# Transposes placed between the value products, half of the second weights split later, head 0 split on three engines

**Profiler page.** The page is one execution under the profiler, slowest core; times in us unless marked ns, Lnnn a source line. Parts: engine busy times, 40 slices in busy tenths (PEclk is TensorE's granted clock), DMA queues, the critical chain, the costliest instruction groups (busy, mean ns, idle before and its releaser), DMA issues.

```text
span 1058.5 us, 19764 instructions
## 1 busy us (share of the span) xinstructions
PE 1031.0 (97%) x6776; PEld 903.4 (85%) x6776; DVE 730.9 (69%) x1513; ACT 497.4 (47%) x977; POOL 449.0 (42%) x473
## 2 busy tenths in 40 slices
PE   6899999999899999999999999999999999999998
PEld 5688888878789888988998898889889888898987
DVE  5677777784785787687678668857656765866543
ACT  5688888873433453444444336435233333432321
POOL 7799999961363324243232233233322243323000
PEclk9999999999999999999999999999999999999999
DMA  7766666645223132212312532432331332132141
GB/s 234 252 180 176 173 176 173 175 135 155 93 78 101 40 111 90 80 61 80 120 60 80 189 110 100 127 123 70 100 120 62 118 102 98 61 109 91 61 139 40
DMA packets 117860, 122.90 MB, mean 116 GB/s; under 512 B 44000, under 2 KB 84960, under 8 KB 117792
## 3 DMA queue, kind: packets, MB, share of 16 engines
q1 hardware_dynamic: 117792, 121.99, 37.4%
HBM read 103.01 MB, written 18.95 MB: 115 GB/s over the span
## 4 chain that ended last, share of the span: by engine, by line
PE 91%; DVE 4%; DMA 2%; ACT 1%; issue 1%; POOL 1%; SPq 0%; DVEq 0%; POOLq 0%; ACTq 0%
PE ps_up L708 10%; PE ps_up L709 10%; PE ps_up L710 10%; PE ps_acc L755 7%; PE ps_acc L754 7%; PE ps_acc L756 7%; PE ps_s L755 5%; PE ps_s L754 5%; PE ps_s L756 5%; PE ps_s L613 4%; PE ps_up L624 3%; PE ps_x L647 2%; PE ps_x L646 2%; PE ps_x L645 2%; PE ps_up L691 2%; PE ps_acc L613 2%
## 5 line engine op out<-in xcount | busy, mean ns | idle before, releaser
L708 PE MATMUL ps_up<-z,w 128*128 128x256 f32 x896 | 255.9, 286 | 4.6 <-DVE z L1166 3.7
L709 PE MATMUL ps_up<-z,w 128*128 128x256 f32 x896 | 254.6, 284 | 0.0
L710 PE MATMUL ps_up<-z,w 128*128 128x256 f32 x896 | 254.5, 284 | 0.0
L548 POOL TENSOR_TENSOR w_f<-raw 128x256 f32<-128x256 f32 x64 | 68.8, 1074 | 410.3 <-DMA raw<-in_moe_w_ch 410.3
L708 PEld LDWEIGHTS ps_up<-z,w 128*128 128x128 f32 x896 | 172.6, 193 | 10.5 <-DVE z L1166 4.1
L709 PEld LDWEIGHTS ps_up<-z,w 128*128 128x128 f32 x896 | 172.7, 193 | 5.1
L710 PEld LDWEIGHTS ps_up<-z,w 128*128 128x128 f32 x896 | 173.0, 193 | 0.0
L754 PE MATMUL ps_acc<-w_hi,h 128*128 128x512 f32 x320 | 126.7, 396 | 1.9 <-DVE x_res L1192 1.9
L755 PE MATMUL ps_acc<-w_lo,h 128*128 128x512 f32 x320 | 126.9, 396 | 0.0
L756 PE MATMUL ps_acc<-w_hi,h 128*128 128x512 f32 x320 | 126.4, 395 | 0.0
L1022 ACT ACTIVATE h<-cs 128x768 fp32r<-128x768 f32 x64 | 54.1, 846 | 126.0 <-DVE cs L1273 126.0
(11 more groups left out here) (162 smaller groups left out, 2480.4 us busy)
## 6 DMA issues: line engine op xcount, KB each, us to landing
raw<-in_moe_w_ch SPq DMA_DIRECT2D x80, 512.0 KB, 3.6
qk_raw<-in_q SPq DMA_DIRECT2D x32, 288.0 KB, 3.9
qk_raw<-in_k SPq DMA_DIRECT2D x32, 288.0 KB, 4.4
cum_b<-cum_dram SPq DMA_DIRECT2D x32, 288.0 KB, 4.1
x_in<-x_dram SPq DMA_DIRECT2D x18, 512.0 KB, 4.1
u_dram<-x_in SPq DMA_DIRECT2D x9, 512.0 KB, 2.8
v_raw<-in_v SPq DMA_DIRECT2D x32, 128.0 KB, 3.2
w_f<-in_moe_w_ch SPq DMA_DIRECT2D x4, 1024.0 KB, 8.1
```

The lines of the kernel that those rows point to most:

```text
L548: pool.tensor_tensor(to[:, I5, 1], a21, a22, ALU.add).then_inc(s1_done, 1)
L708: nc.tensor.matmul(bank, w_hi, z_hi, start=(start and c == 0), stop=False, skip_group_check=True)
L709: nc.tensor.matmul(bank, w_hi, z_lo, start=False, stop=False, skip_group_check=True)
L710: last = nc.tensor.matmul(bank, w_lo, z_hi, start=False, stop=(stop and c == 1), skip_group_check=True)
```

**Starting point.**

| what | value |
| --- | --- |
| median of 3 runs | 1063.88 us (1060.95 to 1065.18) |
| the profiled execution's own time | 1060.33 us |
| its span in the profile | 1058.5 us |
| TensorE (PE) busy | 1031.0 us, 97% |
| weight loads (PEld) busy | 903.4 us, 85% |
| VectorE (DVE), ScalarE (ACT), GpSimd (POOL) busy | 730.9, 497.4, 449.0 us |
| 0 to 10 us: PE busy | 0.50 us |
| 10 to 20 us: PE busy | 10.00 us |
| 20 to 30 us: PE busy, DMA share | 10.00 us, 1.04 |
| 30 to 50 us: PE busy, mean granted clock | 16.91 of 20 us, 0.91 |
| 50 to 200 us: PE busy | 150.00 of 150 us |
| 50 to 200 us: DVE, ACT, POOL busy | 117.2, 120.7, 139.2 us |
| 270 to 330 us: PE busy, mean granted clock | 54.41 of 60 us, 0.94 |

**Reference program.**

```python
def attention(q, k, v, s):                      # (4, 8, 576, 64), s (4, 8, 576)
    scores = (q @ k.transpose(0, 1, 3, 2)) / sqrt(64)
    cum = cumsum(maximum(s, 0), axis=-1)
    bias = -(cum[..., :, None] - cum[..., None, :])
    scores = where(causal, -1e9, scores + minimum(bias, 0))
    scores = scores - max(scores, axis=-1, keepdims=True)
    attn = exp(scores)
    attn = attn / (sum(attn, axis=-1, keepdims=True) + 1e-9)
    return attn @ v

def first(x, g_ln, w_ch1, w_ch2):               # x (4, 576, 512)
    xn = (x - mean(x)) / sqrt(var(x) + 1e-6) * g_ln
    return x + maximum(xn @ w_ch1, 0) @ w_ch2

def second(x, U, V, w_ch1, w_ch2):
    u = x + (x.transpose(0, 2, 1) @ U @ V).transpose(0, 2, 1)
    return u + maximum(u @ w_ch1, 0) @ w_ch2
```

**Modification.** In a head other than the first, the transposes of the second and third tile of probabilities are put one by one behind the third to seventh of the value products of the head before, whose order is changed, and which wait for the low parts only from the fifth product on. The second weights of the first network are loaded in sixteen loads of 256 KB, one every second head, in place of four of 1 MB in the first two heads; eight of their sixteen chunks are split during attention, one every four heads, and the other eight in the first five groups of superblock 0. In head 0 the split of q and k is divided over ScalarE, VectorE and GpSimd, and heads 0 and 1 take their cumulated gates from a scan of their own on 128 partitions and no longer through the chip's memory. VectorE takes the bias of tile 3 ahead of the low part of tile 0, and at the first group of superblock 1 both down products stand ahead of the up products. SyncE's loop over the heads is unrolled.

```diff
         with start:
             s_rows = sbuf("s_rows", [HEADS, S], F32, start)
-            ones = sbuf("ones", [HEADS, S], F32, start)
+            ones = sbuf("ones", [P, S], F32, start)
             cum = sbuf("cum", [HEADS, S], F32, start)
...
         w1_hi_a_done, w1_lo_a_done = sem("w1_hi_a_done"), sem("w1_lo_a_done")
         w1_hi_b_done, w1_lo_b_done = sem("w1_hi_b_done"), sem("w1_lo_b_done")
-        w2a_loaded = [sem(f"w2a_loaded{c}") for c in range(JC // KC)]
+        w2a_loaded = [sem(f"w2a_loaded{j}") for j in range(JC)]
         w2a_hi_done, w2a_lo_done = sem("w2a_hi_done"), sem("w2a_lo_done")
...
         @block.sync
         def _(sp):
-            sp.dma_start(s_rows[:], s.rearrange("b h s -> (b h) s")).then_inc(s_loaded, 16)
-
+            s_flat = s.rearrange("b h s -> (b h) s")
             def whole_tiles(flat, u):
...
                 waits_apart(sp, (qk_lo_done, 2 * (u - 1)))
+                if isinstance(u, int) and u == 2:
+                    sp.wait_ge(q_first_done, 1)
                 for a, src in enumerate((q, k)):
...
             load_qk(0, 0)
+            sp.dma_start(cum_b[0][:], s_flat[0:1, :].partition_broadcast(P)).then_inc(c_loaded[0], 16)
+            sp.dma_start(s_rows[:], s_flat).then_inc(s_loaded, 16)
             load_qk(1, 1)
-
+            sp.dma_start(cum_b[1][:], s_flat[1:2, :].partition_broadcast(P)).then_inc(c_loaded[1], 16)
+
+            sp.wait_ge(pads_done, 1)
+            load_v(0)
             sp.wait_ge(cum_done, 1)
             sp.dma_start(cum_dram, cum[:]).then_inc(cum_stored, 16)
+            load_qk(2, 0)
             sp.wait_ge(cum_stored, 16)
-            for p in range(2):
-                load_sums(p, p)
-
-            sp.wait_ge(pads_done, 1)
-            load_v(0)
-            load_qk(2, 0)
             sp.dma_start(gain[:], g_ln.rearrange("(a n) -> a n", a=1).partition_broadcast(P)).then_inc(gain_loaded, 16)
             def load_second(j):
-                sp.dma_start(w2_f[:, j:j + KC], wa2[j * P:(j + KC) * P, :].rearrange("(j p) n -> p j n", p=P)).then_inc(w2a_loaded[j // KC], 16)
-
-            head_alone(0, 0, first=True)
-            load_second(0)
-            load_second(KC)
-            head_alone(0, 1)
-            load_second(2 * KC)
-            load_second(3 * KC)
-            with sp.Fori(1, LAST_M - 1) as m:
-                head_alone(m, 0)
-                head_alone(m, 1)
-            head_alone(LAST_M - 1, 0)
-            load_input(0, 0)
-            load_raw(0)
-            head_alone(LAST_M - 1, 1)
-            load_raw(1)
-            head_alone(LAST_M, 0)
-            head_alone(LAST_M, 1)
+                sp.dma_start(w2_f[:, j], wa2[j * P:(j + 1) * P, :]).then_inc(w2a_loaded[j], 16)
+
+            for u in range(HEADS):
+                head_alone(u // 2, u % 2, first=(u == 0))
+                if u % 2 == 0:
+                    load_second(u // 2)
+                if u == HEADS - 4:
+                    load_input(0, 0)
+                    load_raw(0)
+                if u == HEADS - 3:
+                    load_raw(1)
...
             def round_second(j):
-                waits_apart(pool, (w2a_loaded[j // KC], 16))
+                waits_apart(pool, (w2a_loaded[j], 16))
                 pool.tensor_scalar(w2_hi[:, j], w2_f[:, j], 1.0, 1.0, ALU.mult, ALU.mult).then_inc(w2a_hi_done, 1)
...
                 p = u % 2
+                if u == 0:
+                    waits_apart(pool, (qk_hi_done, 1))
+                    pool.tensor_tensor(k_los[0][:], qk_raws[0][:, 1], qk_his[0][:, 1, 0:S].bitcast(F32), ALU.subtract).then_inc(qk_lo_done, 2)
+                    return
                 waits_apart(pool, (qk_loaded[p], 32 * (u // 2) + 32), (scores_done, QT * (u - 1)))
...
                 if u + 2 < HEADS:
                     split_scores(u + 2)
-                if u in (2, 3):
-                    round_second(u - 2)
-                    second_remainder(u - 2)
-                if u >= 4:
-                    if u % 2 == 0:
-                        round_second(u // 2)
-                    else:
-                        second_remainder(u // 2)
+                if u % 4 == 1:
+                    round_second(u // 4)
+                if u % 4 == 3:
+                    second_remainder(u // 4)
...
                     pool.memset(u_raw[:], 0.0).then_inc(pad_zeroed, 1)
                     pool.memset(v_pad[:], 0.0).then_inc(pad_zeroed, 1)
-                if g == QN:
+                late_chunks = (2, 2, 1, 1, 2)
+                if g < len(late_chunks):
+                    for j in range(JC // 2 + sum(late_chunks[:g]), JC // 2 + sum(late_chunks[:g + 1])):
+                        round_second(j)
+                        second_remainder(j)
+                if g == 5:
                     pool.wait_ge(u_loaded, 4 * 16)
...
                 q2, k_hi, k_lo = qk_his[p][:, 0], qk_his[p][:, 1], k_los[p]
                 if i == 0:
+                    if isinstance(u, int) and u == 0:
+                        pe.wait_ge(q_first_done, 1)
                     pe.wait_ge(qk_lo_done, 2 * u + 2)
...
                 last.then_inc(scores_done, 1)
+            VHI_PHI, VHI_PLO, VLO_PHI = range(3)
+
             def transpose_probs(m, p, i):
...
                 last.then_inc(pt_done, 1)
-            def times_values(m, p, a):
+            def transpose_one(m, p, i, c):
                 u = 2 * m + p
+                if c == 0:
+                    waits_apart(pe, (exp_done, QT * u + i + 1), (pt_lo_done, QT * u + i + 1 - tiles_since(p, i)))
+                done = nc.tensor.transpose(pt_bank(p, i)[:, c * P:(c + 1) * P], prob_of(i)[0][:, c * P:(c + 1) * P], ident)
+                if c == i:
+                    done.then_inc(pt_done, 1)
+
+            def times_values(m, p, a, between=()):
+
+                u = 2 * m + p
+                begin, end = PARTS[a:a + 2]
+                tiles = -(-end // P)
+                passes = [(c, part) for c in range(tiles) for part in (VHI_PHI, VHI_PLO, VLO_PHI)]
                 if a == 0:
...
                 else:
-                    pe.wait_ge(pt_lo_done, QT * u + QT)
+                    passes = [(0, VHI_PHI), (0, VLO_PHI), (1, VHI_PHI), (1, VLO_PHI), (0, VHI_PLO), (1, VHI_PLO)] + passes[6:]
+                    pe.wait_ge(pt_hi_done, QT * u + QT)
                     pe.wait_ge(ot_copied, 2 * u + 1)
-                begin, end = PARTS[a:a + 2]
-                tiles = -(-end // P)
-                for c in range(tiles):
-                    lo, hi = max(c * P, begin), end
-                    bank = ps_x[0:DV, lo - begin:end - begin]
-                    high, low = (pt[:, c * ROW + lo:c * ROW + hi] for pt in (pt_his[p], pt_los[p]))
-                    nc.tensor.matmul(bank, v2[:, c, 0], high, start=(c == 0), stop=False)
-                    nc.tensor.matmul(bank, v2[:, c, 0], low, start=False, stop=False)
-                    last = nc.tensor.matmul(bank, v2[:, c, 1], high, start=False, stop=(c == tiles - 1))
+                for n, (c, part) in enumerate(passes):
+                    if a == 1 and (c, part) == (0, VHI_PLO):
+                        pe.wait_ge(pt_lo_done, QT * u + QT)
+                    lo = max(c * P, begin)
+                    source = pt_los[p] if part == VHI_PLO else pt_his[p]
+                    last = nc.tensor.matmul(ps_x[0:DV, lo - begin:end - begin], v2[:, c, 1 if part == VLO_PHI else 0],
+                                            source[:, c * ROW + lo:c * ROW + end], start=(n == 0), stop=(n == len(passes) - 1),
+                                            skip_group_check=True)
+                    if n in between:
+                        transpose_one(*between[n])
                 last.then_inc(ot_done, 1)
...
                     times_values(*before(m, p), 0)
                 scores(m, p, 4)
-                transpose_probs(m, p, 1)
-                if not first:
-                    times_values(*before(m, p), 1)
-                transpose_probs(m, p, 2)
+                if first:
+                    transpose_probs(m, p, 1)
+                    transpose_probs(m, p, 2)
+                else:
+                    times_values(*before(m, p), 1, between={2: (m, p, 1, 0), 3: (m, p, 1, 1), 4: (m, p, 2, 0), 5: (m, p, 2, 1), 6: (m, p, 2, 2)})
                 if not final:
...
                     pe.wait_ge(hy_lo_done, g + 1)
                     if b < LB:
-                        pe.wait_ge(w2a_lo_done, JC)
+                        pe.wait_ge(w2a_lo_done, 2 * i + 2 if b == 0 else JC)
                     else:
...
             times_values(*LAST_HEAD, 1)
             for g in range(NG):
-                if form(g):
+                if g == QN:
+                    down(g - 1, 0)
+                    down(g - 1, 1)
+                    up_first(g)
+                    up_second(g)
+                elif form(g):
                     up_first(g)
...
             act.wait_ge(pads_done, 1)
             act.wait_ge(eps_set, 1)
```

(24 more changed lines are left out.)

**Estimate beforehand.** The prediction took TensorE to bound the kernel during attention. Its terms of 5, 4.5, 1, 1.5 and 0 us summed to 12 us off 1063.88, giving 1052 us, with 1044 to 1060 us as the range.

**Outcome.** Faster: a run takes 0.66% less time than it did.

The changed kernel took 1056.92 us (median of 8 runs, 1055.0 to 1058.51), the kernel before 1064.41 us beside it. The ratio is 0.9934, with a 95% interval from 0.9914 to 0.9953: 7.5 us, or 0.7%, faster. The profiled execution took 1056.65 us, with a span of 1054.9 us.

The account below looks back on a forecast made before the run.

Parts of the forecast that it names:

- two wrong signs: Forecast gains of 5 us for transposes inside attention heads and 1 us for head 0's start.
- The transposes, forecast 5 us gained: Inside attention heads, five transposes moved behind long products were to gain 0.16 us per head, times 31: 5 us.
- the loads hide behind products of 448 and 512 columns: In attention heads, transposes' 128-column loads, probably dearer than their products, would hide behind long products: 0.16 us per head.
- The rival that I named: In attention, transposes bound by their own streaming; with other delays, 5 us vanish, 6 return: about 1062 us; no separate chance.
- The loads, forecast 4.5 us gained: In the first two heads, sixteen spread weight loads would stop 1 MB loads delaying small transfers: 4.5 us.
- one stretch only: Between 30 and 50 us, TensorE's mean granted clock of 0.91 was counted as worth nearly 2 us more.
- The start of head 0, forecast 1 us gained: In head 0, divided splits start first products about 1.4 us earlier, VectorE's added scans give some back: 1 us.
- the remainder of q would go beside it on VectorE: In head 0, VectorE takes the remainder of q, about 1.41 us long, so first products start about 1.4 us earlier.
- The first four-tile superblock, forecast 1.5 us gained: There, both halves of the previous down product mostly fill TensorE's 3.7 us wait for z; later waits stay uncovered: 1.5 us.
- The eight weight chunks split in superblock 0, forecast 0: GpSimd's eight chunks in superblock 0, about 1.9 us each, run where it is mostly idle, ahead of use: 0.

**Why the prediction was right in its range and wrong in most of its parts.**

I forecast 12 us gained, as a sum of 5, 4.5, 1 and 1.5 us; 7.5 us were measured, inside the range of 1044 to 1060 us, on the side forecast. Two things made the gain: weight loads that no longer delay small transfers, and GpSimd's split of U and V taken out of the first group of superblock 1. With the 1 MB loads put back alone, the kernel took 1064.61 us (ratio to before 1.0005); with the split of U and V put back alone, it took 1063.53 us (0.9993). Either one takes away nearly all of the gain. A slower start of head 0 eats some 2.5 to 4 us of it. The single prices (7.7 and 6.6 us, with 2.3 us for the place of the down products, less the start and 1 us for the transposes) come to more than 7.5 us; each holds a share lost to the lower clock that varies between executions, and they don't simply add.

The time fell inside the range partly by luck. The forecast's two wrong signs, 6 us for the transposes and 3.5 to 5 us for the start, were made up for by a gain that it didn't foresee: without the move of the split of U and V, the kernel takes 1063.53 us, outside the range.

**The transposes, forecast 5 us gained, cost 1 us.** The failed step is "the loads hide behind products of 448 and 512 columns", worth 0.16 us a head. It took most of the 0.1 us of a transpose in a block for the price of its weight load, from rows that can't tell a load from a product. Between long products a transpose added 0.11 us all the same, although its load did run while the long product ran. With the transposes in blocks again, 24 heads took 161.52 us as in the kernel before, with them between 162.39 us. The rival that I named, that they are bound by their own streaming, fits; what the 0.11 us consist of stays open, since the runs show only that a long product ahead doesn't hide them.

**The loads, forecast 4.5 us gained, were right in kind, and brought no less.** The step was that large weight loads delay the small transfers of the first heads. The chain of work that ended last showed, before, a values load of 7.40 us and a store of 5.51 us; between 30 and 50 us TensorE idled for 3.1 us and its clock was 0.91. Heads 1 to 4 won 5.4 us. With the four loads of 1 MB in the first two heads alone put back, the two transfers took 7.35 and 6.82 us, head 4 ended 5.3 us later, and the kernel took 7.7 us more; about 3.6 of these by more time lost to low clock, which the forecast counted for one stretch only. Whether it is the size of the loads or their being put all ahead, no run tells apart; the DMA engines were full for 20 us with them (351 GB/s), and their share was 0.75 without them.

**The start of head 0, forecast 1 us gained, cost some 2.5 to 4 us.** The split itself did get faster: the remainder of k was ready at 7.13 us and not at 9.37 us. The step that failed is that the remainder of q would go beside it on VectorE. In VectorE's program order the scan of head 0's own gates stands ahead of it, behind a broadcast that landed at 7.25 us, so that the remainder of q began only at 9.14 us; and the clipping and the scan of all heads' gates stand ahead of the first bias. Beside a busy GpSimd these two took 1.54 us (0.45 us before) and 2.43 us (1.35 us before). First product at 11.13 us against 9.50, first bias at 14.85 us against 10.44. With head 0 split by GpSimd alone again and the gates taken as before, the kernel took 1054.45 us (ratio to before 0.9904): 2.5 us less by the medians, whose intervals overlap, and 4.1 us less without what is lost to low clock. Head 4 ended 3.8 us earlier than in the changed kernel's trace and 2.4 us earlier than in the quickest other trace with the new start.

**The first four-tile superblock, forecast 1.5 us gained, brought 6.0 us.** Three groups took 28.07 us in place of 34.05 us. The forecast saw the down products fill the wait for z (the input that is split for this superblock), and rightly counted little for it, since nothing is left to cover the later waits: with the down products put back between the up products, 0.6 us was lost apart from low clock, and 2.3 us in all, barely clear of noise. What it didn't weigh is a line of the diff that it never speaks of: the condition under which GpSimd splits U and V went from group 8 to group 5. In group 8 this split ran beside VectorE's subtractions of the weights and stretched them from 0.42 and 0.69 us to 1.65 and 2.59 us; the residual add behind them came late, and TensorE waited 3.0 us (1.9 us in the kernel before). With this one condition set back to group 8, 3.5 us are lost apart from low clock and 3.0 us to it. The GPSIMD Engine Reference of the Trainium skill, section Specifications, says that GpSimd's SBUF interfaces are shared with VectorE, with contention for VectorE instructions in a 2-port perf mode or with two SBUF inputs. This case agrees for two inputs: subtractions with both inputs in SBUF took about four times as long, while the residual add, one of whose inputs lies in PSUM, took 0.68 us beside a busy GpSimd too. It also shows a stretched instruction with one SBUF input, the clipping of the gates in the first 15 us (1.54 us and not 0.45 us); no trace tells in which mode that one ran.

**The eight weight chunks split in superblock 0, forecast 0, cost 0.5 us at most.** The groups of superblock 0 took 42.87 us with them and 42.33 us with all sixteen chunks split during attention, in one trace each without a stretch of low clock there; the times (1056.67 us with all sixteen in attention) show no difference.

**The clock.** Of the 7.5 us, by means over 36 and 8 runs, 4.8 are less time lost at the lower of the clock's two levels (7.4 us a run before, 2.6 us after; 1.2 and not 2.4 GHz), and 2.7 us are work and waits off the path. The waits that the change takes away, of 3.7, 1.9 and together 3.1 us, were in the profiled execution each followed by a stretch of some 3.4 us at a granted clock of 0.50 or 0.51, which costs 1.7 us. This matches the rule in TensorE: Matmul & The Clock Gate of the Trainium skill, section What's actually happening, that the gate follows how busy the engine has been recently. The clock doesn't fall behind each wait in each run: with U and V split in group 8 no such stretch followed the wait of 3.0 us in the profiled execution, though ten runs on average lost 3.0 us more to low clock. Why the kernel with head 0 split as before lost 1.9 us more to low clock than the changed one, in four runs, stays open.

**What to carry to other kernels.**

A cost read from a block of equal instructions doesn't say whether loading or streaming bounds them, so look for a place where one of them stands behind a long product before counting on the load to hide. Before moving work to an idle engine, list what stands ahead of it in that engine's program order and when the slowest input of that lands. Read every line of a diff, one that moves a GpSimd job above all: ask which VectorE instructions run beside it, how long each GpSimd instruction is, and whether TensorE waits on them.

**What the runs showed of the hardware.**

VectorE slows down beside GpSimd by far more than I had expected: a subtraction of 128x256 values in SBUF took 1.65 us and not 0.42 us, one of 128x512 2.59 us and not 0.69 us, and each ended 0.3 to 0.6 us behind the GpSimd instruction that had begun before it. It goes the other way too: GpSimd's high part of v (128x320) took 1.50 us, from 13.68 to 15.18 us, beside VectorE's scan that ended at 14.91 us, and 0.46 us in the heads of the kernel before. A wait of TensorE is priced twice, by its length and by a stretch at 1.2 GHz that follows in some executions: the kernel before took between 1061.30 and 1069.98 us in 36 runs, with mean clocks between 0.997 and 0.988. A transpose of a 128x128 tile of 32-bit values held TensorE for 0.11 us between products and 0.09 to 0.10 us in a block.
